# Attention and two MoE layers in one kernel: reordered score, transposition and output steps

## The diff under test

On TensorE the last rows' scores of the next pair (`last_scores`) go from the head of a pair to the place in front of the fifth key block's products (`value_part(n, ., 4)`) of the pair before. Group 5's transpositions go behind the small score runs, the memory product behind the q transpositions, and phi's transpositions behind the fourth key block's products. VectorE takes group 6's remainders ahead of two maxima and phi's remainders after the next pair's first maximum; ScalarE copies group 0 ahead of phi. The last output block is read bank by bank, two banks by ScalarE and one by VectorE, each after its own last matmul, with one of the three stores issued by SyncE.

```diff
@@ SyncE, end
+            sp.wait_ge(o_middle, 1)
+            sp.dma_start(out[HB * 5 + P:HB * 5 + 2 * P, :], yo[:, 1, 1]).then_inc(y_out[1], 16)
@@ TensorE, pair
                     prob_transposes(m, par, 0)
+                    last_scores(m + 1, old)
                     return
-                last_scores(m, par)
                 prob_transposes(n, old, 1)
                 prob_transposes(n, old, 2)
-                memory_part(n)
                 tile_scores(m, par, 3)
                 if not final:
                     tr_q(m + 1, old)
+                memory_part(n)
                 value_part(n, 0, 0)
...
                     tr_k(m + 1, old)
-                prob_transposes(n, old, 5)
                 tile_scores(m, par, 1)
                 tile_scores(m, par, 0)
+                prob_transposes(n, old, 5)
                 value_part(n, 0, 1)
                 prob_transposes(n, old, 6)
                 value_part(n, 1, 1)
                 value_part(n, 0, 2)
                 value_part(n, 1, 2)
-                tr_phi(m)
                 value_part(n, 0, 3)
                 value_part(n, 1, 3)
+                tr_phi(m)
                 prob_transposes(m, par, 0)
+                if not final:
+                    last_scores(m + 1, old)
                 value_part(n, 0, 4)
                 value_part(n, 1, 4)
@@ TensorE, second_out
+                    if (c, f) == (5, F2 - 1):
+                        last.then_inc(o_last, 1)
+                if (c, f) != (5, F2 - 1):
+                    last.then_inc(f_done, 1)
@@ VectorE, pair
                 max_unit(m, par, 0)
+                if not first:
+                    lo_phi(n)
                 lo(1)
...
                     lo_k(m + 1, 1 - par)
+                lo(6)
                 max_unit(m, par, 7)
                 row_scale(m, 2, 0)
                 max_unit(m, par, 8)
                 row_scale(m, 2, 1)
-                lo(6)
...
                 lo_p(m, 0)
-                lo_phi(m)
...
             pair(PAIRS - 1, 1, final=True)
+            lo_phi(PAIRS - 1)
@@ VectorE, end
+            dve.wait_ge(y_out[1], 48 * 2)
+            dve.wait_ge(o_last, 2)
+            nc.vector.tensor_copy(yo[:, 1, 1], psum[:, 6 * BANK:7 * BANK]).then_inc(o_middle, 1)
@@ ScalarE, pair
+                hi_p(m, 0)
                 hi_phi(m)
-                hi_p(m, 0)
@@ ScalarE, end
+            def read_last():
+
+                act.wait_ge(y_out[1], 48 * 2)
+                for t in (0, 2):
+                    act.wait_ge(o_last, t + 1)
+                    nc.scalar.copy(yo[:, 1, t], psum[:, (5 + t) * BANK:(6 + t) * BANK]
+                                   ).then_inc(o_read, 1)
+                    token = HB * 5 + P * t
+                    act.wait_ge(o_read, 3 * 5 + t // 2 + 1)
+                    act.dma_start(out[token:token + P, :], yo[:, 1, t]).then_inc(y_out[1], 16)
...
-            read_out(B2_TILES // F2 - 1)
+            read_last()
```

More of the change, by code:

```diff
@@ L267, in build @@
         o_read = sem("o_read")
+        o_last = sem("o_last")
+        o_middle = sem("o_middle")
         y_out = [sem(f"y_out{i}") for i in range(2)]
@@ L964, in second_out @@
                                  w[:, 0], w[:, 1], f == 0, f == F2 - 1)
-                last.then_inc(f_done, 1)
+                    if (c, f) == (5, F2 - 1):
+                        last.then_inc(o_last, 1)
+                if (c, f) != (5, F2 - 1):
+                    last.then_inc(f_done, 1)
             pe.wait_ge(g_step, 1)
```

## The computation

```python
scores = where(causal, -1e9, (q @ k.T) / sqrt(D))
a = exp(scores - scores.max(-1)); a /= a.sum(-1) + 1e-9
local = a @ v
qp = phi(q)                                   # elu(q) + 1
mem = (qp @ M_prev) / ((qp * z_prev).sum(-1) + 1e-6)
x = sigmoid(beta) * mem + (1 - sigmoid(beta)) * local   # -> [2304, 512]
x = (silu(x @ w_gate) * (x @ w_val)) @ w_out            # 512 -> 1536 -> 512
h = x @ w_in                                            # 512 -> 2048
y = (h * sigmoid(1.702 * h)) @ w_out2                   # -> [2304, 512]
```

## The kernel as it stood

| what | before |
| --- | --- |
| median of three executions | 1050.94 us |
| profiled execution's own time | 1050.93 us |
| its span in the profile | 1048.9 us |
| TensorE matmuls busy | 1023.4 us (98%) |
| VectorE, ScalarE, GpSimd busy | 628.9, 599.6, 526.8 us |
| attention, 30 to 230 us: TensorE, VectorE, ScalarE, GpSimd busy | 197.73, 176.23, 174.65, 164.68 of 200 us |
| last stretch, 1045 to 1049 us: TensorE busy, ScalarE busy | 0, 1.02 of 4 us |

### Profiler output for the unedited kernel

One profiled execution on the slowest core, in us unless ns is written; L12 is line 12 of the kernel. 1 busy time (PEld: TensorE's weight loads), 2 busy tenths in 40 slices (PEclk: granted clock), 3 DMA queues, 4 the chain that ended last, 5 costly groups with the idle time before them and its releaser, 6 DMA issues. The chain is left out here.

```text
span 1048.9 us, 19167 instructions
## 1 busy us (share of the span) xinstructions
PE 1023.4 (98%) x6054; PEld 951.5 (91%) x6054; DVE 628.9 (60%) x1325; ACT 599.6 (57%) x1342; POOL 526.8 (50%) x502
## 2 busy tenths in 40 slices
PE   7999999998999999999989999999999999999998
PEld 5888888887999999999989999999999988888886
DVE  6888888888986455444988786755322342222221
ACT  5888888897655344443566656666554742323331
POOL 7777878888577675865932330372441830000000
PEclk9999999999899999999989999999999999999999
DMA  6322332220213434445547757324534554344442
GB/s 174 72 53 55 69 70 47 59 48 1 71 54 130 146 127 147 155 143 196 182 153 220 224 169 204 115 106 161 176 131 162 187 177 127 98 128 128 127 124 65
DMA packets 146982, 130.55 MB, mean 124 GB/s; under 512 B 68961, under 2 KB 142433, under 8 KB 146785
## 3 DMA queue, kind: packets, MB, share of 16 engines
q1 hardware_dynamic: 140128, 121.55, 38.3%
q10 hardware_dynamic: 6784, 8.13, 2.3%
HBM read 80.88 MB, written 48.76 MB: 124 GB/s over the span
## 5 line engine op out<-in xcount | busy, mean ns | idle before, releaser
L675 PE MATMUL psum<-xop,wop 128*128 128x384 f32 x840 | 282.4, 336 | 2.4 <-ACT u L1603 1.1
L676 PE MATMUL psum<-xop,wop 128*128 128x384 f32 x840 | 281.6, 335 | 0.0
L677 PE MATMUL psum<-xop,wop 128*128 128x384 f32 x840 | 281.6, 335 | 0.0
L675 PEld LDWEIGHTS psum<-xop,wop 128*128 128x128 f32 x840 | 158.5, 189 | 4.2 <-issue 2.0
L676 PEld LDWEIGHTS psum<-xop,wop 128*128 128x128 f32 x840 | 158.5, 189 | 0.0
L677 PEld LDWEIGHTS psum<-xop,wop 128*128 128x128 f32 x840 | 158.4, 189 | 0.0
L1172 DVE TENSOR_TENSOR hh<-hs,hh 128x384 fp32r<-128x384 f32 x96 | 57.3, 600 | 140.3 <-ACT hh L1568 140.3
L1824 POOL TENSOR_TENSOR wop<-wst,wop 128x512 fp32r<-128x512 f32 x60 | 84.9, 1431 | 85.1 <-ACT wop L1454 85.1
L1568 ACT CAST hh<-hs 128x384 fp32r<-128x384 f32 x96 | 49.1, 513 | 124.9 <-PE psum L677 119.8
L675 PE MATMUL psum<-wo,hh 128*128 128x512 f32 x288 | 112.1, 389 | 0.8 <-DVE hh L1172 0.8
L676 PE MATMUL psum<-wo,hh 128*128 128x512 f32 x288 | 112.1, 389 | 0.0
(11 more groups left out here) (165 smaller groups left out, 2230.1 us busy)
## 6 DMA issues: line engine op xcount, KB each, us to landing
hid<-v_ring SPq DMA_DIRECT2D x216, 192.0 KB, 2.0
hs<-hid SPq DMA_DIRECT2D x180, 192.0 KB, 2.4
hs_more<-hid SPq DMA_DIRECT2D x42, 192.0 KB, 2.7
wst<-in_moe_w_in_dram SPq DMA_DIRECT2D x20, 256.0 KB, 3.7
out_dram<-yo ACTq DMA_DIRECT2D x18, 256.0 KB, 3.1
q_in<-in_q_dram SPq DMA_DIRECT2D x32, 128.0 KB, 2.4
v_in<-in_v_dram SPq DMA_DIRECT2D x32, 128.0 KB, 2.3
wo_raw<-in_moe_w_out_dram SPq DMA_DIRECT2D x16, 256.0 KB, 3.3
```

Of the source, the lines that this page charges most:

```text
L675: nc.tensor.matmul(dst, ah, bh, start=start, stop=False, skip_group_check=True)
L676: nc.tensor.matmul(dst, ah, bl, start=False, stop=False, skip_group_check=True)
L677: return nc.tensor.matmul(dst, al, bh, start=False, stop=stop, skip_group_check=True)
```

## Forecast, written ahead of the run

TensorE was taken to bound the kernel; 1050.9 us less 4.5 us from the pairs of heads and 1.0 us at the end gave 1045.4 us, between 1041 and 1050.

## Measured

Slower: a run takes 0.87% more time than it did.

| what | before | after |
| --- | --- | --- |
| median | 1050.94 us | 1060.42 us (1056.49 to 1062.15) |
| profiled execution's own time | 1050.93 us | 1062.15 us |
| its span in the profile | 1048.9 us | 1060.1 us |
| TensorE matmuls busy | 1023.4 us (98%) | 1026.4 us (97%) |
| VectorE, ScalarE, GpSimd busy | 628.9, 599.6, 526.8 us | 626.3, 596.3, 527.2 us |

The ratio of the times is 1.0087 (95% interval 1.0064 to 1.0109): the kernel became slower by 0.6 to 1.1%. The time of a pair is the distance between two starts of the last-row scores (99.69 and 114.91 us before, 102.72 and 118.42 us after).

What follows compares the result with a forecast made beforehand.

Steps and rivals of the forecast that it cites:

- The change can win only the time that TensorE stands still: Attention loop: TensorE hardly pauses, so only its idle time can be won, 0.45 us a pair, at most 0.68.
- The expected 0.3 us a pair: Attention loop: of 0.45 us real loss a pair at two stops, about 0.3 us kept, 15 x 0.3 = 4.5 us.
- The first stop: Ahead of third key block's products, 0.39 us idle for VectorE's remainders; goes because small scores arrive about 0.5 us sooner.
- The second stop: Ahead of fourth key block's products, 0.29 us idle for VectorE's remainders; attacked by taking next remainders ahead of two maxima.
- The strongest way to slower: Next pair's first maximum held back by later maxima, phi remainders: 0.3 us net a pair, 1054.4 us; slower over 0.2%: 0.10.
- The end, 1.0 us less: After the last matmul: two of three block copies are read while TensorE still works, one remains; about 1.0 us less.

## Looking back

### Why the prediction was wrong

The prediction was 1045.4 us, between 1041 and 1050; 1060.42 us was measured. The main cause is the place of the last-row scores, for which the prediction's sum had no term at all. With them alone put back behind the fifth key block's products the changed kernel took 1049.98 us instead of 1060.42; with them alone moved in the kernel before it took 1064.53 us beside 1050.83. They hold the end of these products back by 1.03 us (102.72 to 103.75 us in the trace of one pair). ScalarE's copy of the finished pair waits for that end, and the rounding of v and of the next two groups of transposed probabilities stand behind it in ScalarE's list. ScalarE was idle for 0.59 us there, VectorE for 0.78 us behind it, and the second and third score runs then stopped for 0.49 and 0.48 us, waiting for maxima, where each had stopped for 0.17 us before. A pair went from 15.22 to 15.70 us.

On these lists the Trainium skill says in its page "PSUM — Partial Sum Buffer", section "Engine vs sequencer instructions": the queues of ScalarE, VectorE and GpSimd are strictly first in, first out, and matmuls finish in program order. The trace agrees: the rounding of the two groups needs nothing of the copy, and their transpositions had begun at 104.42 us, yet it began only at 105.97 us, behind the copy, which had waited until 104.71, and behind v; with the two groups put in front of both in ScalarE's list VectorE's idle 0.78 us was gone (the time rose to 1074.76 us, since v then came later still and the first key block's products stopped for 1.45 us).

Point by point:

- "The change can win only the time that TensorE stands still": right, and this held for most of the loss too; no engine's busy time grew by more than 3.0 us, the waits did. The rest went with TensorE's lower clock in the profiled execution, at the start and in the last pair.
- The expected 0.3 us a pair from the two stops ahead of the third and fourth key blocks' products: this is the step that failed. It counted the stops as losses of their own, and it priced the moves only by what they bring nearer: the delay that the last-row scores' new place puts on the products behind them was put at nothing, without a reason, and measured 1.03 us; a pair took 15.70 us with it and 15.25 us with the scores put back. The gain was mis-sized as well. The first stop was to go because the small scores would arrive about 0.5 us sooner. Where only group 5's transpositions were moved, the stop of 0.39 us went, but the one ahead of the small score runs grew from 0.17 to 0.45 us, since these transpositions had filled a wait for a maximum; the scores started only 0.16 us sooner in the pair, and the pair fell by the same 0.16 us, to 15.06. With all moves but the scores' a pair took 15.25 us, no less than before. This fits a pair whose time is set by a ring of waits through maxima, rounding, remainders and the next scores, along which stops on TensorE only move; the ring itself was not followed link by link.
- The second stop, attacked by taking the next remainders earlier, though the products would also ask sooner: the objection was right, and nearly all of the stop stayed, 0.25 us instead of 0.29.
- The strongest way to slower, that later maxima and phi's remainders hold the next pair's first maximum back: the wrong place. The first maximum was no obstacle after the change, since the first score run, which needs it, did not stop for it. With the last-row scores put back that run did stop for this maximum, by 0.39 us, but there VectorE had itself waited 0.31 us for those scores. And putting VectorE's order back did not help: the first score run then stopped for this maximum too (0.28 us between matmuls), a pair took 16.30 us and the kernel 1067.88 us, slower, not faster. That way's 0.3 us a pair was also too small: the 13 pairs of the loop grew by 7.32 us, 0.56 us each, and the last pair with its output by 4.48 us.
- The end, 1.0 us less: right. It took 1.20 us less, from the last matmul's start to the end of the span, and 1.19 us less with the last-row scores put back.

What is left open: of the 4.48 us in the last pair, some is waiting (one wait for a maximum there took 1.43 us) and some TensorE's lower clock; the split into about 1.7 and 2.8 us is an estimate. No trace was followed round the whole ring of waits.

### What to carry to other kernels

Before work is moved ahead of something on a busy engine, ask who waits for the thing that is pushed back, and what stands behind that wait in the waiter's list; here 1.03 us of scores ahead of six small matmuls cost 0.5 us in every pair through a copy on another engine that before had not waited in the pair shown. A stop in the profile is not yet a gain: look whether the work to be moved is itself filling another wait, and compare the time from one round of the loop to the next, not the stop. When an order is changed at many places, move each alone as well: here one move carried the whole loss, and all the others together left the kernel at 1049.98 us beside 1050.83 us.

### What the runs showed of the hardware

TensorE's clock differed at the start of the kernel between profiles, although the instructions up to there are the same. One line of the stretches by windows, before and after (stretch, its length, busy us of TensorE, its weight loads, VectorE, ScalarE and GpSimd, granted clock, DMA share, GB/s):

```profile
15.00:30.00 15.00, 12.57 (x91) 10.08 (x87) 12.91 (x44) 12.66 (x37) 13.01 (x16) 1.00 0.48 123
```

```profile
15.00:30.00 15.00, 13.41 (x74) 10.67 (x73) 10.45 (x39) 11.14 (x32) 12.15 (x15) 0.77 0.42 114
```

After the change five transpositions at 16.83 us took 1.33 us instead of 0.77, the lower of the two levels (1.2 GHz). Ahead of its first scores TensorE had stood idle for 2.41 us there, and for 1.92 us before. The kernels with the scores alone or group 5 alone moved and the one with VectorE's order put back, after 3.03, 2.52 and 2.58 us of idle time, had the low clock too (0.75, 0.72 and 0.72 on the mean of 15 to 30 us), and the one with groups 1 and 2 ahead of the finished pair, after 2.26 us, for a shorter time (0.89); the one with the scores put back, after 1.69 us, had not (1.00). That the idle time decides it was not tried.
